# Moving three of seven x remainders per block from GpSimd to VectorE in a three-stage float32 kernel

**Profile.** One profiled execution on the slowest core, in us unless ns is written; L12 is line 12 of the kernel. 1 busy time (PEld: TensorE's weight loads), 2 busy tenths in 40 slices (PEclk: granted clock), 3 DMA queues, 4 the chain that ended last, 5 costly groups with the idle time before them and its releaser, 6 DMA issues.

```text
span 1023.9 us, 15751 instructions
## 1 busy us (share of the span) xinstructions
PE 993.3 (97%) x5856; PEld 961.0 (94%) x5856; DVE 581.2 (57%) x919; ACT 408.5 (40%) x650; POOL 544.9 (53%) x557
## 2 busy tenths in 40 slices
PE   6999999989999999999999989999899999999998
PEld 6999999979999999999999989999799999999997
DVE  5678888945454444554445536555455555555555
ACT  5777777864445242343323622333311112211110
POOL 4733333699988432465316998999921135431111
PEclk9999999999999999999999999999999999999999
DMA  7322224225887354554552725875975655665531
GB/s 201 82 85 69 69 69 138 94 70 218 330 338 294 136 218 155 192 198 175 186 178 91 267 94 204 312 286 225 370 241 198 219 215 200 242 247 205 205 114 62
DMA packets 45217, 191.78 MB, mean 187 GB/s; under 512 B 22241, under 2 KB 24289, under 8 KB 32097
## 3 DMA queue, kind: packets, MB, share of 16 engines
q1 hardware_dynamic: 45072, 190.89, 51.6%
q10 hardware_dynamic: 80, 0.03, 0.0%
HBM read 134.81 MB, written 56.10 MB: 186 GB/s over the span
## 4 chain that ended last, share of the span: by engine, by line
PE 89%; POOL 6%; issue 2%; ACT 1%; DVE 1%; DMA 1%; SPq 1%; POOLq 0%; DVEq 0%
PE y_ps L697 19%; PE ab_ps L676 15%; PE y_ps L701 15%; PE d_ps L676 12%; PE b_ps L676 9%; PE a_ps L676 6%; PE num_ps L599 5%; PE proj_ps L550 4%; PE kv_ps L569 4%; POOL x_ops L348 1%; PE q_tr_ps L581 1%; POOL g_split L325 1%; POOL up_w L309 1%; POOL x L260 1%; PE kv_ps L563 1%
## 5 line engine op out<-in xcount | busy, mean ns | idle before, releaser
L325 POOL TENSOR_TENSOR g_split<-hid,g_split 128x384 fp32r<-128x384 f32 x168 | 165.2, 1017 | 330.3 <-ACT g_split L915 330.3
L1081 DVE TENSOR_TENSOR x<-y_ps,x 128x384 f32<-128x384 f32 (+1 forms) x258 | 155.2, 603 | 140.4 <-PE y_ps L697 91.1
L697 PE MATMUL y_ps<-g_split,dn_w 128*128 128x384 f32 x1152 | 206.7, 338 | 8.7 <-issue 8.7
L697 PEld LDWEIGHTS y_ps<-g_split,dn_w 128*128 128x128 f32 x1152 | 202.7, 190 | 10.2 <-issue 10.2
L676 PE MATMUL ab_ps<-x_ops,up_w 128*128 128x384 f32 x900 | 171.7, 336 | 1.6 <-DVE hid L1054 1.6
L676 PEld LDWEIGHTS ab_ps<-x_ops,up_w 128*128 128x128 f32 x900 | 158.2, 188 | 3.4 <-DVE hid L1054 2.3
L701 PE MATMUL y_ps<-dn_w,g_split 128*128 128x512 f32 x648 | 151.8, 393 | 4.1 <-issue 4.1
L701 PEld LDWEIGHTS y_ps<-dn_w,g_split 128*128 128x128 f32 x648 | 122.4, 189 | 29.7 <-issue 4.5
L676 PE MATMUL d_ps<-x_ops,up_w 128*128 128x384 f32 x720 | 144.1, 334 | 0.0
L676 PEld LDWEIGHTS d_ps<-x_ops,up_w 128*128 128x128 f32 x720 | 126.5, 188 | 0.0
L915 ACT CAST g_split<-hid 128x768 fp32r<-128x768 f32 x84 | 68.4, 834 | 106.2 <-DVE hid L1087 96.0
(11 more groups left out here) (68 smaller groups left out, 1219.1 us busy)
## 6 DMA issues: line engine op xcount, KB each, us to landing
up_w<-up_kept SPq DMA_DIRECT2D x40, 1792.0 KB, 7.4
up_kept<-up_w SPq DMA_DIRECT2D x20, 1792.0 KB, 8.8
dn_w<-dn_kept SPq DMA_DIRECT2D x28, 1024.0 KB, 4.8
dn_kept<-dn_w SPq DMA_DIRECT2D x14, 1024.0 KB, 8.7
d_raw<-w_out SPq DMA_DIRECT2D x14, 512.0 KB, 6.1
q_in<-q_t SPq DMA_DIRECT2D x8, 576.0 KB, 4.0
out<-x SPq DMA_DIRECT2D x18, 256.0 KB, 6.2
v_one<-v_n SPq DMA_DIRECT2D x32, 128.0 KB, 3.4
```

Source lines behind the costliest of these rows:

```text
L325: nc.gpsimd.tensor_tensor(g_split[:, q % 2, 1, at, :], hid[:, u % 3, at, :], g_split[:, q % 2, 0, at, :].bitcast(F32), ALU.subtract).then_ ...
L697: mm = nc.tensor.matmul(y_ps[:, o % 3, 0:HALF], dn_w[:, q % 2, wp, c, n % KC * P:(n % KC + 1) * P], g, start=c == 0 and m == 0, stop=c == ...
L1081: nc.vector.tensor_tensor(to, of, to, ALU.add).then_inc(y_summed, 1)
```

**Starting point.**

| | before |
|---|---|
| median of 3 runs | 1025.7 us (1025.16 to 1028.92) |
| profiled execution, time / span | 1025.68 us / 1023.9 us |
| mean granted TensorE clock | 0.992 |
| busy: PE, DVE, ACT, POOL | 993.3, 581.2, 408.5, 544.9 us |
| chain that ended last | PE 89%, POOL 6%, issue 2% |
| PE idle at the ends of blocks 0, 2 and 3 | 1.86, 4.71, 4.09 us |

**Computes.**

```python
def phi(x):
    proj = np.einsum('bhsd,df->bhsf', x, w_phi)
    proj = proj - np.max(np.abs(proj), axis=-1, keepdims=True)
    return np.concatenate([np.exp(proj), np.exp(-proj)], axis=-1)
q_p, k_p = (phi(q), phi(k))                       # q, k, v: 4 x 8 x 576 x 64, w_phi: 64 x 128
kv = np.einsum('bhsf,bhsd->bhfd', k_p, v)
z = np.sum(k_p, axis=2)
num = np.einsum('bhsf,bhfd->bhsd', q_p, kv)
den = np.einsum('bhsf,bhf->bhs', q_p, z)[..., None] + 1e-06
x = (num / den).transpose(0, 2, 1, 3).reshape(2304, 512)
h = x @ w_in                                      # 512 x 2048
x = np.maximum(h, 0.0) ** 2 @ w_out               # 2048 x 512
gate = 1.0 / (1.0 + np.exp(-(x @ w_gate)))        # 512 x 1536
out = gate * (x @ w_val) @ w_out2                 # 1536 x 512
```

**Change tried.** Block 0 keeps all seven rests on Pool. For blocks 1 to 5 Pool makes rests 0 to 3; DVE makes rest 4, 5 and 6 after the first, second and third sum of the last pair's down product of the block before. A second semaphore, `x_lo_dve`, counts DVE's rests; PE and Pool wait on the one that applies.

```diff
--- before.py
+++ after.py
@@ -156,12 +156,20 @@
         dn_stored = [sem(f"dn_stored{i}") for i in range(2)]
         dn_landed = [sem(f"dn_landed{i}") for i in range(2)]
         diff_set, diff0_set, x_hi, x_lo = sem("diff_set"), sem("diff0_set"), sem("x_hi"), sem("x_lo")
+        x_lo_dve = sem("x_lo_dve")
         prod_done, s1_copied, sum_set = sem("prod_done"), sem("s1_copied"), sem("sum_set")
         a_copied, a_used = sem("a_copied"), sem("a_used")
         relu_set, sq_set, sig_set, gated_set = sem("relu_set"), sem("sq_set"), sem("sig_set"), sem("gated_set")
         g_hi, g_lo = sem("g_hi"), sem("g_lo")
         y_done, y_summed, out_stored = sem("y_done"), sem("y_summed"), sem("out_stored")
 
+
+        def pool_rests(blk):
+
+            return OPS if blk == 0 else 4
+
+        def pool_rests_before(blk):
+            return sum(pool_rests(n) for n in range(blk))
 
         def prepared_up(u):
 
@@ -329,7 +337,8 @@
 
                 t = blk % NB
                 if i == 0:
-                    pool.wait_ge(x_lo, OPS * blk)
+                    pool.wait_ge(x_lo, pool_rests_before(blk))
+                    pool.wait_ge(x_lo_dve, OPS * blk - pool_rests_before(blk))
                     if blk >= NB:
                         pool.wait_ge(y_summed, y_before(PAIRS[0] * (t + 1)))
                 for k in range(2):
@@ -394,7 +403,7 @@
                         for j in range(4):
                             g_rest(q, j)
                     if ends:
-                        for i in range(3, OPS):
+                        for i in range(3, pool_rests(blk + 1)):
                             x_rest(blk + 1, i)
                     if n == 1:
                         divide(UNITS - 1, 1, BATCHES - 1, 1)
@@ -655,7 +664,10 @@
                     if n is not None and i < 2:
                         pe.wait_ge(up_lo, 2 * n + 1 + i)
                     if u == units_of(q)[0] and p == 0:
-                        pe.wait_ge(x_lo, OPS * blk + i + 1)
+                        if i < pool_rests(blk):
+                            pe.wait_ge(x_lo, pool_rests_before(blk) + i + 1)
+                        else:
+                            pe.wait_ge(x_lo_dve, OPS * blk - pool_rests_before(blk) + i - pool_rests(blk) + 1)
                     if i == 0 and u >= 2:
                         if u - 2 >= U2 and (u - U2) % 2 == 1:
                             pe.wait_ge(a_used, (u - 2 - U2) // 2 + 1)
@@ -1095,6 +1107,15 @@
                 nc.vector.tensor_tensor(hid[:, u % 3, 0, :], bank_a[u % 2], hid[:, (u - 1) % 3, 0, :],
                                         ALU.mult).then_inc(a_used, 1)
 
+            def x_rest(blk, i):
+                t = blk % NB
+                src = {4: x_diff[:, 2], 5: rows_of(t, 1, 1), 6: x_diff[:, 3]}[i]
+                dve.wait_ge(x_hi, OPS * blk + i + 1)
+                for k in range(2):
+                    r = nc.vector.tensor_tensor(x_ops[:, i, 1, k], src[:, k], x_ops[:, i, 0, k].bitcast(F32),
+                                                ALU.subtract)
+                r.then_inc(x_lo_dve, 1)
+
             for kind, n, q in steps():
                 blk, p, pairs = block_of(q)
                 if kind == "up":
@@ -1115,6 +1136,8 @@
                     results = YN if q < Q2 else ON
                     for i in range(results):
                         sum_up(q, i)
+                        if p == pairs - 1 and blk + 1 < 2 * NB and i < 3:
+                            x_rest(blk + 1, pool_rests(blk + 1) + i)
 
 
 def kernel(q, k, v, w_phi, moe_w_in, moe_w_out, moe2_w_gate, moe2_w_val, moe2_w_out):
```

**Forecast.** PE was taken to bound the kernel where the change acts; 1025.7 + 0.5 (block 1) + 0.2 (blocks 0 and 3) + 0.8 (block 2) = 1027.2 us. The forecast was 1027.0 us, 8 in 10 between 1024.8 and 1029.5.

**Effect.** About level: a run takes 0.44% more time than it did.

| | before | after |
|---|---|---|
| median, same chip | 1026.83 us (1025.16 to 1029.44, 5 runs) | 1030.59 us (1030.23 to 1036.69, 5 runs) |
| ratio after / before | | 1.0044 (95% interval 1.0026 to 1.0063) |
| profiled execution, time / span | 1025.68 / 1023.9 us | 1032.88 / 1031.1 us |
| mean granted TensorE clock | 0.992 | 0.988 |
| busy PE, DVE, POOL | 993.3, 581.2, 544.9 us | 996.5, 603.0, 516.4 us |

The kernel became slower by 0.44%, about 4.5 us by this ratio; the two medians differ by 3.8 us. The profiled execution of after lost 7.2 us of span and lies 2.3 us above the median of after; its rows show where time goes, the medians how much.

What follows compares the result with a forecast made beforehand.

Steps and rivals of the forecast that it cites:

- No wait of PE ends on the moved rests, and the stalls of 4.71 and 4.09 us stay: Rests made behind four hidden ones, used only in the next block's first unit; both PE stalls stay, 4.71 and 4.09 us.
- the faster case: The 4.09 us PE stall goes, with its slow restart: 1020 us; faster by over 0.5% had chance 0.04.
- Pool's saved 6 us end in its wait for ScalarE's cast before 614.32 us: After block 2, Pool reaches its next task at about 596 instead of 602.08 us; the 6 us become idle time.
- The ends of blocks 1, 0 and 3 cost 0.5 + 0.2 us: DVE's rests delay sums: PE waits 0.5 us at block 1's end, 0.2 us after blocks 0 and 3.
- The end of block 2 costs 0.8 us: After block 2 Pool splits weights beside DVE; a rest may take 1.8 us and PE may wait 0.8 us.
- the sum: The forecast's addition: 1025.7 + 0.5 + 0.2 + 0.8 = 1027.2 us, with nothing for the end of block 4.
- Slower: doubled rests and a slow restart, 1032 us: Contention doubles rests at every boundary and waits slow PE's restart: 1032 us; slower by over 0.5% had chance 0.06.
- The range: The forecast's time interval for the whole kernel, 1024.8 to 1029.5 us around 1027.0 us, held 8 in 10.

**Why the prediction was wrong.**

The main cause: behind block 2 three of DVE's rests ran side by side with Pool's weight splitting, which the change itself had brought forward by 6 us. A subtraction that takes 0.55 us alone took up to 1.64 us there (8.37 us in one execution with only these three rests on DVE), the sums behind it came late, PE waited for a PSUM buffer, and in both profiled executions of the changed kernel the granted clock then fell a second time. From the start of block 2's last down product to block 3's first matmul it took 14.29 us instead of 9.79; about 1.6 of these 4.5 us are the lower clock behind the old 4.71 us stall, which kernels without the loss show too (10.95 and 11.26 us for the same stretch). With only these three rests on DVE the kernel took 1.0050 times as long as before, with the other twelve on DVE and these on Pool 0.9994, and with all fifteen on DVE but Pool waiting for these three 0.9997.

Point by point:

- *No wait of PE ends on the moved rests, and the stalls of 4.71 and 4.09 us stay.* Right for the rests themselves and for the first stall: 4.70 us after. The second was there in one profiled execution of the changed kernel (4.22 us); in the other a wait of 5.17 us for a DVE sum stood in its place, so the faster case that was named, 1020 us with that stall gone, did not come.
- *Pool's saved 6 us end in its wait for ScalarE's cast before 614.32 us.* Right: the 2.36 us wait became 11.58 us. Pool came to it 4.4 us earlier, not 6, since it too ran slower beside DVE, and the cast came 4.9 us later. What was not followed up is what the earlier Pool would meet on its way there: DVE.
- *The ends of blocks 1, 0 and 3 cost 0.5 + 0.2 us.* Too much: no PE wait on a sum there. The estimate added durations (0.55 + 0.55 + 0.56 = 1.66 us a sum); but a pair of subtractions takes 1.02 us and the next sum starts 1.40 us after the last one, because each instruction's end overlaps the next one's start. Three buffers cover that.
- *The end of block 2 costs 0.8 us.* **This is the step that failed, in its size.** The meeting of DVE and Pool was in the sum, with 1.8 us for a rest. Measured were 1.70, 2.73 and 2.71 us; the subtractions that the price came from reached 1.36 us, so two of them allowed 2.7. PE waited 1.78 us in one profiled execution of the changed kernel and 1.3 + 1.8 us in the other; with only these three rests on DVE it waited 1.3 + 1.8 us once and 5.56 us once. Behind the waits the granted clock fell again in three of these four executions (0.72 of full from 606 to 612 us in the first, against 1.00 before), and the sum had no term for that at this end. The whole stretch took 2 to 7 us more in the four than the 11.26 us of the same work with Pool held back.
- *Slower: doubled rests and a slow restart, 1032 us.* The mechanism was named, but as something for every block end, with a chance of 0.06. One end, the only one where Pool had work to bring forward, was enough; that its price came near the measured time is luck.
- The range ended at 1029.5 us and the median was 1030.59. A wait as long as 5.56 us, behind one subtraction of 8.37, was in no row that it was priced from.

What stays open: how much of the median loss the later long products of DVE take. In one profiled execution of the changed kernel such a product (7.93 us) made PE wait 5.17 us, the 4.09 us stall at the block's end disappeared, and block 3 took 145.97 us instead of 142.91, from its first matmul to that of block 4; in another of the same kernel there was none, and the loss was there all the same. Over all seven profiled executions block 3 took 144.3 to 146.0 us in the three with such a product and 142.9 to 143.8 in the four without. How often it occurs in the runs without a trace is not shown, nor whether the change makes it more frequent: one of the three is the kernel with Pool held back, which lost nothing. What decides whether DVE takes turns with Pool or is held up for Pool's whole run was not tried.

**What to carry to other kernels.**

When work leaves an engine, look not only at where its saved time ends but at what its next work, now earlier, will run beside: here the relief of Pool made it the rival of the very instructions that were taken from it. Work put between steps that another engine waits for (sums that free PSUM buffers) must be priced at its worst duration beside that neighbour, not at its duration alone. Where the relieved engine has slack, it can be made to wait until the instructions that it would disturb are through. Here that cost nothing: held back for 5.90 us, Pool still waited 3.7 us for its next cast, and the kernel took 0.9997 times as long as before.

**What the runs showed of the hardware.**

DVE subtractions with both inputs in SBUF slow down beside Pool instructions on SBUF (0.55 us alone, up to 1.64 in turns), while DVE sums with one input in PSUM kept 0.55 us in the same microseconds. Pool slows as well: its pair of weight remainders took 3.16 instead of 2.54 us. The Trainium skill, "SBUF — State Buffer", section "Who interferes with whom", says that a DVE instruction with two SBUF inputs contends with a GpSimd instruction that reads SBUF and that one with at most one SBUF input, outside the two-port modes, does not; the traces agree with both. It calls the port pair that the two share an exclusive lock, held for a whole instruction. One trace goes further than that: a DVE subtraction did not get through after one Pool instruction (about 1.25 us) but took 8.37 us, from 595.48 to 603.85, while Pool ran on until 604.43.

The granted clock fell behind PE's idle time of 4.7 us in every profile, and in two executions of the changed kernel again at or just behind waits of 1.3 to 1.8 us: the first six matmuls of the down product behind the 4.7 us took 2.27 us at the lower of its two levels (1.2 and 2.4 GHz), and six at the higher take 1.04. With two such waits the fastest execution of the kernel with only block 3's rests on DVE kept the full clock from 596 us on. Behind a stall of 1.85 to 1.87 us at the end of block 0 the 48 matmuls took 10.15 us in one execution of the changed kernel and 8.58 in another, so that difference is not the change's doing.
